# Fewer conditions for extra slots, another start of the first gated blocks, and moved waits, in a fused attention, expert and gated-product kernel

## What was changed

Five things are changed. The extra slots run in pairs under four conditions, for which the count of slots is rounded up to a pair in the table (two more steps on VectorE). Six scatters, in place of four, are issued ahead of the gathers. Slot 0 waits for six low halves of `w34`, and its second layer for all eight. The last low half of each group is computed on VectorE, with a semaphore of its own. The first group runs the a-blocks of f = 0 and 1, then their b-blocks, with the waits for the weights and for the last token split placed between them.

```diff
@@ -41,7 +41,7 @@
 SUB = (SW + P - 1) // P
 PITCH = 448
 MORE = (NTOK - 1) // SW
-SLOTS = E + (NTOK - 1) // SW
+SLOTS = E + 2 * -(-((NTOK - 1) // SW) // 2)
 WN = KF * DM
 CHUNKS = 4
 RAW = 16 * (KF // CHUNKS + 1)
@@ -291,7 +291,7 @@
         "m_done", "mT_act", "mT_dve", "m0_zero", "m0h_done", "m0l_done"))
     mh_done, ml_done, ab_done, as_done, pr_done, ph_done, pl_done = (sem(n) for n in (
         "mh_done", "ml_done", "ab_done", "as_done", "pr_done", "ph_done", "pl_done"))
-    o_done, os_done, g2_done = sem("o_done"), sem("os_done"), sem("g2_done")
+    o_done, os_done, g2_done, last_pl_done = sem("o_done"), sem("os_done"), sem("g2_done"), sem("last_pl_done")
     stored = [sem(f"stored{r}") for r in range(4)]
 
     block = ctx.enter_context(nc.Block())
@@ -471,9 +471,10 @@
         slots = sp.value_load(t_count[0:1, 0:1], min_val=E, max_val=SLOTS)
         with sp.Fori(0, E) as t:
             slot(t)
-        with sp.Fori(E, SLOTS) as t:
-            with sp.If(t < slots):
-                slot(t)
+        with sp.Fori(0, (SLOTS - E) // 2) as m:
+            with sp.If(m * 2 + E < slots):
+                with sp.Fori(0, 2) as u:
+                    slot(m * 2 + E + u)
 
 
     @block.gpsimd
@@ -574,13 +575,13 @@
                 in_offset=bass.IndirectOffsetOnAxis(ap=first_ids[:, k:k + 1].bitcast(U32), axis=0)
                 ).then_inc(xs0_landed, 16)
 
-        for i in range(4):
+        for i in range(6):
             scatter(i)
         pool.wait_ge(x_stored, 16 * NT)
         pool.wait_ge(ids_done, 1)
         for k in range(SUB):
             gather(k)
-        for i in range(4, NT):
+        for i in range(6, NT):
             scatter(i)
 
         pool.wait_ge(scattered, 16 * NT)
@@ -603,7 +604,7 @@
                 in_=o_sb[:, t % 4, :], in_offset=None).then_inc(stored[t % 4], 16)
 
         for g in range(NG):
-            for f in range(KF):
+            for f in range(KF - 1):
                 low_product(g * KF + f)
                 if g >= 1 and f < 4:
                     store(4 * (g - 1) + f)
@@ -800,6 +801,8 @@
             for k in range(KD):
                 if f == 0:
                     need(pe, mT_act if k < 2 else mT_dve, t * 2 if k < 2 else t)
+                    if isinstance(t, int) and k == 0:
+                        pe.wait_ge(w34_lo_done, KF)
                 w = slice(f * DM + k * P, f * DM + (k + 1) * P)
                 mm = three(b_m[k][:, 0:SW], w_hi[:, 1, w], w_lo[:, 1, w], h_hi[:, f % 2, 0:SW], h_lo[:, f % 2, 0:SW],
                            f == 0, f == KF - 1)
@@ -821,33 +824,42 @@
         w34(7)
         pe.wait_ge(table_done, 1)
         slots = pe.value_load(t_count[0:1, 0:1], min_val=E, max_val=SLOTS)
-        pe.wait_ge(w34_lo_done, KF)
+        pe.wait_ge(w34_lo_done, KF - 2)
         slot(0)
         with pe.Fori(1, E) as t:
             slot(t)
-        with pe.Fori(E, SLOTS) as t:
-            with pe.If(t < slots):
-                slot(t)
-
+        with pe.Fori(0, (SLOTS - E) // 2) as m:
+            with pe.If(m * 2 + E < slots):
+                with pe.Fori(0, 2) as u:
+                    slot(m * 2 + E + u)
+
+
+        def up(g, f, half):
+
+            acc = (b_a, b_b)[half][f % 2]
+            for k in range(KD):
+                w = [slice(f * DM + k * P, f * DM + (k + 1) * P), slice(k * FF + f * P, k * FF + (f + 1) * P)][half]
+                mm = three(acc[:], w_hi[:, half, w], w_lo[:, half, w], m_hi[:, k, :], m_lo[:, k, :],
+                           k == 0, k == KD - 1)
+            return mm
 
         def group(g):
-            for f in range(KF):
+            if isinstance(g, int):
+                pe.wait_ge(m0l_done, slots)
+                pe.wait_ge(wl_done, slots * KF + 1)
+                up(g, 0, 0)
+                pe.wait_ge(wl_done, slots * KF + 2)
+                up(g, 1, 0)
+                pe.wait_ge(xl_done, slots * KD + KD)
+                pe.wait_ge(wl_done, slots * KF + KF)
+                up(g, 0, 1).then_inc(ab_done, 1)
+                up(g, 1, 1).then_inc(ab_done, 1)
+            for f in range(2 if isinstance(g, int) else 0, KF):
                 need(pe, pr_done, g * KF + max(f - 1, 0))
-                if isinstance(g, int):
-                    pe.wait_ge(wl_done, slots * KF + (f + 1))
-                    if f == 0:
-                        pe.wait_ge(m0l_done, slots)
-                elif f == 0:
+                if f == 0:
                     pe.wait_ge(ml_done, g)
-                for acc, half in ((b_a[f % 2], 0), (b_b[f % 2], 1)):
-                    if isinstance(g, int) and f == 0 and half:
-                        pe.wait_ge(xl_done, slots * KD + KD)
-                        pe.wait_ge(wl_done, slots * KF + KF)
-                    for k in range(KD):
-                        w = [slice(f * DM + k * P, f * DM + (k + 1) * P), slice(k * FF + f * P, k * FF + (f + 1) * P)][half]
-                        mm = three(acc[:], w_hi[:, half, w], w_lo[:, half, w], m_hi[:, k, :], m_lo[:, k, :],
-                                   k == 0, k == KD - 1)
-                mm.then_inc(ab_done, 1)
+                up(g, f, 0)
+                up(g, f, 1).then_inc(ab_done, 1)
             for u in range(4):
                 if isinstance(g, int) and u == 1:
                     pe.wait_ge(mT_act, slots * 2)
@@ -855,7 +867,10 @@
                 for f in range(KF):
                     if u == 0:
                         pe.wait_ge(ph_done, g * KF + (f + 1))
-                        pe.wait_ge(pl_done, g * KF + (f + 1))
+                        if f < KF - 1:
+                            pe.wait_ge(pl_done, g * (KF - 1) + (f + 1))
+                        else:
+                            pe.wait_ge(last_pl_done, g + 1)
                     tok = slice(u * P, (u + 1) * P)
                     mm = three(b_o[u % 2][:, 0:DM], p_hi[:, f, tok], p_lo[:, f, tok], w34_hi[:, f, :], w34_lo[:, f, :],
                                f == 0, f == KF - 1)
@@ -996,9 +1011,10 @@
         slot(0)
         with act.Fori(1, E) as t:
             slot(t)
-        with act.Fori(E, SLOTS) as t:
-            with act.If(t < slots):
-                slot(t)
+        with act.Fori(0, (SLOTS - E) // 2) as m:
+            with act.If(m * 2 + E < slots):
+                with act.Fori(0, 2) as u:
+                    slot(m * 2 + E + u)
 
 
         def split_m(g):
@@ -1281,7 +1297,10 @@
         link(dve.tensor_tensor(s_a, s_in, by_slot(rank_w), ALU.mult))
         link(dve.tensor_reduce(col(1), s_a, AXX, ALU.add))
         link(dve.tensor_scalar(t_expert[:], col(1), -1.0, float(E), ALU.mult, ALU.add))
-        dve.tensor_copy(t_count[:, 0:1], last_slot[0:1, E - 1:E]).then_inc(table_done, 1)
+        link(dve.tensor_scalar(col(0)[:, 0:(SLOTS - E) // 2], slot_no[0:1, E:SLOTS:2, 0], last_slot[0:1, E - 1:E], None,
+                               ALU.is_lt))
+        link(dve.tensor_reduce(col(1)[:, 0:1], col(0)[:, 0:(SLOTS - E) // 2], AXX, ALU.add))
+        dve.tensor_scalar(t_count[:, 0:1], col(1)[:, 0:1], 2.0, float(E), ALU.mult, ALU.add).then_inc(table_done, 1)
         dve.wait_ge(table_done, 1)
 
 
@@ -1328,9 +1347,10 @@
         slot(0)
         with dve.Fori(1, E) as t:
             slot(t)
-        with dve.Fori(E, SLOTS) as t:
-            with dve.If(t < slots):
-                slot(t)
+        with dve.Fori(0, (SLOTS - E) // 2) as m:
+            with dve.If(m * 2 + E < slots):
+                with dve.Fori(0, 2) as u:
+                    slot(m * 2 + E + u)
 
 
         dve.wait_ge(gi_landed, 16)
@@ -1344,8 +1364,10 @@
         def products(g):
             for f in range(KF):
                 dve.wait_ge(as_done, g * KF + f + 1)
-                need(dve, pl_done, g * KF + max(f - 1, 0))
+                need(dve, pl_done, g * (KF - 1) + max(f - 1, 0))
                 dve.tensor_tensor(prod[:, f % 2, :], b_b[f % 2][:], a_sb[:, f % 2, :], ALU.mult).then_inc(pr_done, 1)
+            dve.wait_ge(ph_done, g * KF + KF)
+            low(p_lo[:, KF - 1, :], prod[:, (KF - 1) % 2, :], p_hi[:, KF - 1, :]).then_inc(last_pl_done, 1)
 
         def outputs(g):
             for u in range(4):
```

## The computation

```python
state = f[:, :, t, :, None] * state + np.einsum('bhd,bhe->bhde', k[:, :, t], v[:, :, t])
y[:, :, t] = np.einsum('bhd,bhde->bhe', q[:, :, t], state)          # B 4, H 8, S 768, D 48
...
expert_idx = np.argmax(logits, axis=1)                              # N 3072, D 384, E 8, F 1024
for e in range(E):
    mask = expert_idx == e
    h = np.maximum(x[mask] @ w1[e], 0.0)
    out[mask] = gate_w[mask, None] * (h @ w2[e])
...
a = x @ w1
b = x @ w2
h = a * b @ w3
return (h @ w_out).astype(np.float32)
```

## The kernel as it stood

| What | Value |
|---|---|
| Time, median of 3 | 750.49 us |
| Profiled execution, its own time | 749.98 us |
| Its span | 748.2 us |
| TensorE busy | 724.1 us (97%) |
| VectorE, ScalarE, GpSimd busy | 322.1, 281.4, 211.7 us |
| Granted clock, mean of the core | 0.994 |
| Slots that run | 8 (64 first-layer evictions of 8 each) |
| Scatters and gathers on GpSimd: one starts after the other by | 1.26 us |
| Gathers, from issue to landing | 3.1 us |
| Index data for the gathers ready (cast at 176.16 us, 0.17 us) | 176.3 us |
| p_lo on GpSimd, mean of 48 | 1285 ns |
| prod (128x512) on VectorE, mean of 48 | 691 ns |
| Granted clock from 436.7 to 442.7 us; in the stretches beside it | 0.72; 1.00 |

### Its profile

The page is one execution under the profiler, slowest core; times in us unless marked ns, Lnnn a source line. Parts: engine busy times, 40 slices in busy tenths (PEclk is TensorE's granted clock), DMA queues, the critical chain, the costliest instruction groups (busy, mean ns, idle before and its releaser), DMA issues.

```text
span 748.2 us, 13666 instructions
## 1 busy us (share of the span) xinstructions
PE 724.1 (97%) x4832; PEld 645.6 (86%) x4832; DVE 322.1 (43%) x528; ACT 281.4 (38%) x520; POOL 211.7 (28%) x246
## 2 busy tenths in 40 slices
PE   5999999999999999999999989999999999999995
PEld 3999999956699999999999978988988989889885
DVE  6777776647437546556465531211212112112110
ACT  6666666434135535445354332212123022121220
POOL 7656666307720000000000003214133052141341
PEclk9999999999999999999999999999999999999998
DMA  8787885254478435355244340000000010000001
GB/s 253 195 231 218 257 241 145 66 163 137 149 234 228 133 120 168 93 159 165 88 136 148 116 150 0 1 11 32 1 23 20 0 42 0 11 32 0 25 18 42
DMA packets 78542, 79.51 MB, mean 106 GB/s; under 512 B 20688, under 2 KB 66776, under 8 KB 78512
## 3 DMA queue, kind: packets, MB, share of 16 engines
q1 hardware_dynamic: 75184, 68.88, 31.4%
q0 software_dynamic: 3328, 10.25, 3.8%
HBM read 64.09 MB, written 15.02 MB: 106 GB/s over the span
## 4 chain that ended last, share of the span: by engine, by line
PE 71%; issue 16%; POOL 10%; ACT 1%; DVE 0%; DMA 0%; POOLq 0%; DVEq 0%
PE bank L773 9%; PE bank L775 9%; PE bank L774 9%; POOL p_lo L596 7%; PE b_a L773 6%; PE b_a L774 6%; PE b_a L775 6%; PE b_a L633 4%; PE bank L642 3%; PE bank L673 3%; POOL out L601 3%; PE bank L682 3%; PE bank L662 3%; PE bank L743 3%; PE b_a L743 3%
## 5 line engine op out<-in xcount | busy, mean ns | idle before, releaser
L596 POOL TENSOR_TENSOR p_lo<-prod,p_hi 128x512 fp32r<-128x512 f32 x48 | 61.4, 1285 | 430.2 <-ACT p_hi L1017 430.2
L1014 ACT COPY a_sb<-b_a 128x512 f32<-128x512 f32 x48 | 28.2, 587 | 224.4 <-PE bank L775 224.4
L1348 DVE TENSOR_TENSOR prod<-bank,a_sb 128x512 f32<-128x512 f32 x48 | 33.2, 691 | 165.9 <-ACT a_sb L1014 165.9
L978 ACT ACTIVATE h_hi<-b_a 128x432 fp32r<-128x432 f32 x64 | 34.0, 532 | 119.5 <-PE b_a L775 119.5
L1313 DVE SCALAR_TENSOR_TENSOR h_lo<-b_a,h_hi 128x432 fp32r<-128x432 f32 x64 | 38.8, 606 | 90.8 <-ACT h_hi L978 90.8
L773 PE MATMUL bank<-h_hi,w_hi 128*128 128x432 f32 x192 | 70.1, 365 | 0.1
L773 PE MATMUL b_a<-x_hi,w_hi 128*128 128x432 f32 x192 | 68.9, 359 | 1.2 <-DVE w_lo L1244 1.2
L1244 DVE TENSOR_TENSOR w_lo<-w_raw,w_hi 128x768 fp32r<-128x768 f32 x72 | 67.4, 956 | 6.0
L775 PE MATMUL b_a<-x_hi,w_lo 128*128 128x432 f32 x192 | 68.7, 358 | 0.0
L774 PE MATMUL b_a<-x_lo,w_hi 128*128 128x432 f32 x192 | 68.7, 358 | 0.0
L775 PE MATMUL bank<-h_hi,w_lo 128*128 128x432 f32 x192 | 68.7, 358 | 0.0
(11 more groups left out here) (199 smaller groups left out, 1430.9 us busy)
## 6 DMA issues: line engine op xcount, KB each, us to landing
w_raw<-sets SPq DMA_DIRECT2D x80, 192.0 KB, 3.3
w_raw<-sets SPq DMA_DIRECT2D x40, 384.0 KB, 3.8
ring_all<-qkvf SPq DMA_DIRECT2D x24, 384.0 KB, 4.0
xs<-x_sorted SPq DMA_DIRECT2D x9, 772.0 KB, 5.9
ring_f<-qkvf SPq DMA_DIRECT2D x24, 192.0 KB, 4.2
ring_all<-qkvf SPq DMA_DIRECT2D x24, 192.0 KB, 3.5
x_recurrence<-x_all SPq DMA_DIRECT2D x24, 192.0 KB, 3.6
w_sb<-w_t SPq DMA_DIRECT2D x8, 512.0 KB, 5.0
```

The lines of the kernel that those rows point to most:

```text
L596: pool.tensor_tensor(p_lo[:, f, :], prod[:, f % 2, :], p_hi[:, f, :].bitcast(F32), ALU.subtract).then_inc(pl_done, 1)
L978: act.activation(h_hi[:, f % 2, 0:SW], b_h[f % 2][:, 0:SW], ACT.Relu).then_inc(hh_done, 1)
L1014: act.copy(a_sb[:, f % 2, :], b_a[f % 2][:]).then_inc(as_done, 1)
L1348: dve.tensor_tensor(prod[:, f % 2, :], b_b[f % 2][:], a_sb[:, f % 2, :], ALU.mult).then_inc(pr_done, 1)
```

## Measured

The kernel now needs 1.1% less time.

The changed kernel takes 742.19 us (median of 4 runs, 740.96 to 743.04) against 750.4 us before; the ratio is 0.9893, with a 95% interval of 0.987 to 0.9916. That is 8.0 us less by the ratio, where 3.9 were forecast. The profiled execution took 742.6 us, its span is 740.8 us.

A forecast was written before the change was run, and what follows sets the result against it. TensorE was taken to bound the kernel almost everywhere the change acts, busy in 97% of the span. Terms -1.1 - 0.8 - 0.7 - 1.5 + 0.2 = -3.9 us gave 746.6 us, range 744.4 to 748.8.

The forecast's parts named there:

- The skipped conditions: Border between experts and groups: seven skips at 0.34 us each; four, with one more addition each, about 1.6 us: -0.8 us.
- The lower clock behind the gap: First matmuls after the border gap: eight at 0.2 us extra, 1.6 us; avoiding it left open, -0.7 us as an expectation.
- The other order of the first gated blocks: First group's blocks: brings nothing by itself, since the second half of the weights was ready before.
- The last low half: Each group's last low half: TensorE waits six times, 1.5 us in all; VectorE takes about 0.7 against GpSimd's 1.28: -1.5 us.
- The start of slot 0: After the last W34 products: wait for the last one's copies until 199.10 us moved to the second layer, covered: -1.1 us.
- Six scatters first: Ahead of the gathers: two more scatters make the last gather start 1.1 us later, landing just before the transposes: +0.2 us.
- The strongest case for slower: Gathers 1.5 us late, lower clock for another 1.6 us, skips no faster: about 753 us; slower given 0.05.

## Review

### Why the kernel became faster, and why by twice the forecast

**Main cause.** The kernel became 8 us faster, where 3.9 were forecast, and two parts carry most of it. The first is the number of conditions that are skipped between the experts and the gated groups: TensorE's first gated matmul started 2.71 us after its last expert matmul with seven, and 0.40 us after it with four, and the lower clock that followed the long gap went with it. With the four paired conditions alone the kernel took 747.15 us against 750.4; with the seven put back into the changed kernel it took 745.8 against 742.2. The second is the last low half of each group: with that alone on VectorE the kernel took 746.56 us, and a group 0.49 us less. The third, smaller one is the earlier start of slot 0, 1.4 us by the traces.

**The skipped conditions, forecast at -0.8 us, with 0.7 more for the clock.** This is the step that failed most: the border gave 3.8 us where the two terms made 1.5. I divided TensorE's visible gap of 2.4 us by seven, got 0.34 us a skip, and let three skips fewer take 0.8 us off. The gap does not scale that way: four skips leave 0.2 to 0.3 us, single or paired, and seven leave 2.4 to 2.7, single or paired. I read a visible gap as what is left of the skipping after the matmuls that TensorE already had in hand have covered the rest. So three skips fewer took 2.2 to 2.4 us, 0.73 to 0.79 each, and not 0.34. The covering is my reading and has not been shown directly, and only four and seven conditions were run, so a threshold between them is not excluded; that the number and not the form of the conditions decides is shown, by four single ones (gap 0.26 us) and seven around inner loops (gap 2.7 us).

The runs changed the conditions on all engines at once. That TensorE's own are the ones that count is read from the traces: with the four paired conditions alone its first gated matmul starts at 437.19 us, before VectorE's two last weight splits of that stretch begin (437.95 us) and ScalarE's two last casts end (438.65 us), and so before either had come to its own conditions, while in the kernel before the same splits stand at 437.61 us and TensorE starts only at 439.07. It was not waiting for them, although the row names w_lo. Nor does the loading of code differ in amount: every one of the eight profiles counts 17 and 13 packets on the two instruction queues. When each engine had its code was not compared.

VectorE shows the same shape: a skip more costs it 0.51 us for a single condition and 0.71 for a paired one, but four single ones at 0.51 us would be 2.0 us and its idle time was 1.13, so about 0.9 us seems hidden there too (0.6 with paired ones). The Trainium skill, Advanced Engine Details and Errata, section Control Flow Timing, gives about 108 ns for a compare-and-branch and 51 ns for a branch; two compares and a branch for a skipped condition inside a loop would make 0.27 us, an estimate from that page, and VectorE's measured 0.51 us is nearly twice that. Why TensorE's share per skip is higher still, and why the paired form costs it hardly more, stays open.

**The lower clock behind the gap.** I counted 1.6 us for it, and 0.7 as an expectation. The size is right: the first nine gated matmuls took 3.69 us in the trace of before, most of them at the lower of the two levels of 1.2 and 2.4 GHz (starts 0.43 us apart, a mean granted clock of 0.75 over 436.0 to 442.7 us), and 2.13 us at 1.00. Whether it falls varies from one execution to the next with the long gap: in its profiled execution the kernel with only the low half moved had the gap and kept 1.00. The times show two clusters, and the mean granted clock of each execution separates them without exception. Of 26 runs of the kernel before, 10 lie between 747.9 and 748.8 us, all with a mean clock of 0.997; 15 between 750.3 and 751.5 and one at 749.8, all with 0.992 or 0.994. The other kernels with seven conditions split in the same way: with the order alone, the low half alone and seven paired conditions 6, 5 and 6 of 10 runs have 0.994 and take 2.3 to 2.6 us more than the rest; in the changed kernel with the seven put back 4 of 5 have 0.994, and the fifth is only 0.9 us faster. All 24 runs of the three kernels with four conditions, the changed one among them, have 0.996 to 0.998. So the two clusters are the runs that kept the clock and those that lost it. Their distance of 2.3 us is more than the 1.56 us of the first block; 0.003 of 748 us is 2.2 us, but with rounded figures anything from 1.5 to 3.0, so where the other 0.7 us lies stays open. The change not only shortens the gap, it takes the draw away.

This also sets how the runs compare. Against the runs of the kernel before that kept the clock (mean 748.5 us) the changed kernel (mean 742.1) gains 6.4 us, and the four paired conditions alone (mean 747.2) 1.3 us; against the others (mean 750.8) they gain 8.7 and 3.7. The last low half alone gains 3 us in either group (745.5 against 748.5, 747.8 against 750.8).

**The other order of the first gated blocks, forecast at nothing.** Alone it is nothing (750.35 us, ratio 0.9991). But I judged it in the kernel before, where the gap gave VectorE time to finish the weights. Once the gap is gone, the first b-block of the old order waits 0.50 us for them, and the new order covers just that: in the changed kernel VectorE finishes them at 438.84 us, and the first b-block starts at 440.37 without a wait. The two parts were not run together without the rest. The stretch from the last matmul of slot 7 to the tenth gated matmul, which in both orders follows the first a-block, took 436.36 to 442.76 = 6.40 us before and 435.75 to 438.32 = 2.57 us after: 3.8 us less, 2.3 from the gap and 1.5 from the clock; with the conditions alone it took 436.68 to 439.83 = 3.15 us.

**The last low half, forecast at -1.5 us.** TensorE waits for this half once a group, and VectorE, which is faster at it than GpSimd, takes the wait away. That mechanism was right and its term was mis-sized: the period of a group fell from 49.84 to 49.35 us, in the kernel with this part alone and in the changed one alike, so six groups give 2.9 us. I took the 1.5 us from the list of waits, which counts idle time from the modelled end of a matmul. That end lies 0.34 us after its start, while starts are 0.17 us apart when nothing holds them, so the list left out half of each stall. GpSimd also did the seventh and eighth low halves back to back, 2.55 us for two from 524.63 us, so the eighth began about 0.5 us after its input was there; on VectorE it took 0.93 us rather than my 0.7, and was done at 521.50, before TensorE reached its piece at 521.94.

**The start of slot 0, forecast at -1.1 us.** Before, the last W34 product ended at 198.02 us and the second matmul of slot 0 began at 199.44; after, 198.75 and 198.78. That is 1.4 us: 1.1 of waiting, as forecast, and 0.3 around the restart, of which 0.1 is that the second matmul came 0.30 us after the first instead of 0.20. The changed kernel with the seven conditions put back shows the same 1.4 us without a shift of the trace: its transposes begin at 186.36 us against 186.35, and the second matmul of slot 0 at 198.03 against 199.44. No run has this part alone. The last low half, which the second layer needs, is done at 199.86 us, during the first block.

**Six scatters first, forecast at +0.2 us.** The last gather starts at 182.94 us instead of 180.97, 1.2 us more than the 0.77 us by which this whole trace is late. With 3.1 us to land it is there at 186.0, and the transposes begin at 187.12 with no wait: no cost. In the changed kernel with the seven conditions put back the last gather starts at 182.17 us, 1.2 us later than before, and the transposes begin at the same time as before. The strongest case for slower, late gathers, did not come; its 753 us was 750.5 + 1.5 + 1.6 with none of the gains taken off.

**Sum by the traces.** -1.4 for slot 0, -3.8 for the border, -3.0 for the groups (the last output starts at 732.53 in place of 739.96 us, and 4.4 of these 7.4 us it has from before the groups), +0.8 by which all ahead of slot 0 stood later: -7.4 us, which is 740.8 - 748.2. Without the late start it is -8.2 us, the difference of the two medians, and without the 1.5 us of the clock -6.7, near the 6.4 us gained on the runs that kept the clock. Against the forecast of -3.9 us the border gave 2.3 us more, the groups 1.5 more, slot 0 0.3 more, and the scatters did not cost their 0.2. The direction was right, and so was every place that was given a gain; that the result lay so far off is the size of two terms, of the skips and of the stalls, and the 0.5 us of the block order, which was given nothing.

### What to carry to other kernels

Conditions that are skipped at run time cost time, here on TensorE and on VectorE, and on neither was the idle time proportional to their number: four left TensorE 0.3 us, seven 2.5. Count them, measure the gap at two numbers, and do not scale a single one. For stalls of a pipelined TensorE, compare the start-to-start time with that of its undisturbed neighbours; the idle time in a list of waits can be half the loss. When a kernel's times fall into two clusters, sort them by the mean granted clock before comparing medians. Judge parts of a change together where one brings the work of another forward: an order of blocks that is worth nothing today is worth 0.5 us once the gap ahead of it is closed.

### What the runs showed of the hardware that I had not expected

- Three skipped conditions more cost TensorE 2.2 to 2.4 us, while four cost it 0.2 to 0.3 us in all. On VectorE a skip more is 0.51 us, or 0.71 with an inner loop in it.
- A gap of about 2.5 us in TensorE's work was followed by a lower granted clock in four of the five profiled kernels that had it (mean 0.75 to 0.78 over 436.0 to 442.7 us) and not in the fifth (1.00).
- The mean granted clock of an execution tells which way it went: of 45 runs of the kernel before, the 17 at 0.997 took 747.7 to 748.8 us and the 28 at 0.992 or 0.994 took 749.8 to 751.5.
